# A fused attention, gated mixer and MLP block on one core: warm-up matmuls on TensorE, one more head in the mixer's score banks, and a bank of its own for the fifth transposed tile

### What does this kernel compute?

```python
# attention, masked by blocks of 64 (a query block sees key blocks up to its own)
scores = scale * q @ k.T;  scores[block_i < block_j] = -1e9
attn = exp(scores - rowmax(scores));  attn /= sum(attn) + 1e-9
x = attn @ v                                   # [4, 576, 512] after merging heads
# gated mixer
h = relu(x @ w_in); u, v = halves(h)           # w_in 512 x 1024
v_n = (v - mean(v)) / sqrt(var(v) + 1e-6)
v_s = w_spatial @ v_n + b_spatial              # over the sequence, 576 x 576
y = (u * v_s) @ w_out                          # 512 x 512
# MLP
yn = (y - mean(y)) / sqrt(var(y) + 1e-6) * g_ln
out = y + relu(yn @ w_ch1) @ w_ch2             # 512 -> 2048 -> 512
```

### Which lines change?

TensorE runs ten matmuls of the identity with itself ahead of the first scores, as soon as the identity is built, and six more behind them. Head 8 (the first of the second batch) keeps its second scores in banks 2 and 3 like the heads before it, so that banks 1 and 2 are used from head 9 on. For heads 0 to 7 the transposes of tile 4 go to bank 4, which no mixer group needs before head 8; for all heads ScalarE copies tile 4 in one instruction and no longer in two. The pieces of w_in are loaded and split with the v half first, and fewer of all pieces during heads 0 to 6 (four where there were eight). VectorE makes one low part of x ahead of an `invert` and no longer behind it. In the last batch's mixer the first three units are handled five groups later, and GpSimd waits for the low parts of the normalised v before the first.

```diff
-        pt = place("pt", PT_STEP * (NT - 1) + S)
+        pt = place("pt", PT_STEP * NT + P * (NT - 1))
...
-        def t_place(t):
-            return (0, 0) if t in (3, 1) else (1, KEYS[2] if t == 0 else 0)
+        def t_place(n, t):
+            if t == NT - 1 and n < H:
+                return m_bank[:, 1, 0:NT * LAST]
+            at = KEYS[2] if t == 0 else 0
+            return t_bank[:, 0 if t in (3, 1) else 1, at:at + (t + 1) * ROWS[t]]
...
-            elif t == 4:
+            elif t == 4 and n >= H:
                 pe.wait_ge(t_copied_act, len(ACT_TILES) * n + 2)
+            elif t == 4 and n >= 1:
+                pe.wait_ge(t_copied_act, len(ACT_TILES) * n)
...
         def second_in_mixer(n):
-            return n < H
+            return n <= H
...
                 if g == 0:
-                    eng.wait_ge(exped, NT * H)
+                    eng.wait_ge(exped, NT * (H + 1))
+                else:
+                    eng.wait_ge(t_copied_act, len(ACT_TILES) * H)
                 return
...
-        for k in range(KD):
-            for half in range(2):
+        for half in (1, 0):
+            for k in range(KD):
                 cols = slice(FFH * half, FFH * (half + 1))
...
-        PIECES_PER_HEAD = [2] + [1] * (H - 2) + [0, 2, 2, 1, 2, 2]
-        PIECES_V, PIECES_S = 2 * KD, 2 * KD + NT
+        PIECES_PER_HEAD = [1, 1, 0, 1, 0, 1, 0, 2, 2, 3, 2, 2, 2]
+        PIECES_V, PIECES_U, PIECES_S = KD, 2 * KD, 2 * KD + NT
...
-        UNIT_AFTER = [1, 3, 5, S0 - 1, S0 + 1, S0 + 3, S0 + 5, W0 - 1, W0, W0 + 1]
+        UNIT_AFTER = [U0 + 1, U0 + 3, U0 + 5, S0 - 1, S0 + 1, S0 + 3, S0 + 5, W0 - 1, W0, W0 + 1]
...
                 for f in unit_at(g, 0):
+                    if f == 0:
+                        pool.wait_ge(vn_lo_done, NT * B)
                     scale_unit(f)
...
-                bank, at = t_place(t)
-                src = t_bank[:, bank, at:at + (t + 1) * w].rearrange("p (j q) -> p j q", q=w)
-                if t == NT - 1:
-                    act.activation(pt_rows(t, t), src[:, 0:t, :], ACT.Copy)
-                    act.activation(pt[0:LAST, PT_STEP * t + P * t:PT_STEP * t + S], src[0:LAST, t, :], ACT.Copy
-                                   ).then_inc(t_copied_act, 1)
-                else:
-                    act.activation(pt_rows(t, t + 1), src, ACT.Copy).then_inc(t_copied_act, 1)
+                src = t_place(n, t).rearrange("p (j q) -> p j q", q=w)
+                act.activation(pt_rows(t, t + 1), src, ACT.Copy).then_inc(t_copied_act, 1)
...
-            dve.memset(pt[BLOCK:P, PT_STEP * (NT - 1) + P * (NT - 1):PT_STEP * (NT - 1) + S], 0.0).then_inc(consts_set, 1)
+            dve.memset(m_bank[LAST:P, 1, (NT - 1) * LAST:NT * LAST], 0.0).then_inc(consts_set, 1)
...
                     elif step == 1:
+                        for b, k in x_split_at(n - 1, 3):
+                            split_x(b, k)
                         if n + 1 < HEADS:
                             invert(n + 1, 0)
-                        for b, k in x_split_at(n - 1, 3) + x_split_at(n, 1):
+                        for b, k in x_split_at(n, 1):
                             split_x(b, k)
...
             def score_first(n):
                 pe.wait_ge(q_scaled, n + 1)
-                if 1 <= n <= H:
+                if 1 <= n <= H + 1:
                     pe.wait_ge(exped, NT * (n - 1) + FIRST)
-                elif n > H:
+                elif n > H + 1:
                     pe.wait_ge(exped, NT * n)
...
             def score_second(n):
-                if n >= H:
+                if n > H:
                     pe.wait_ge(exped, NT * n + FIRST)
                 elif n >= 1:
                     pe.wait_ge(exped, NT * n)
...
+            pe.wait_ge(ident_set, 2)
+            def keep_warm(count):
+                for _ in range(count):
+                    pe.matmul(t_bank[:, 0, 0:P], ident[:, :], ident[:, :], start=True, stop=True)
+
+            keep_warm(10)
             pe.wait_ge(masks_set, 5)
             pe.wait_ge(consts_set, 7)
             score_first(0)
             score_second(0)
-            pe.wait_ge(ident_set, 2)
+            keep_warm(6)
```

More of the change, by code:

```diff
@@ L795, in copy_transposed @@
                 dve.tensor_copy(pt_rows(t, t + 1),
-                                t_bank[:, t_place(t)[0], 0:(t + 1) * P].rearrange("p (j q) -> p j q", q=P)
+                                t_place(n, t).rearrange("p (j q) -> p j q", q=P)
                                 ).then_inc(t_copied_dve, 1)
@@ L1011, in transpose_tile @@
                 transposed_free(pe, n, t)
-                bank, at = t_place(t)
+                place = t_place(n, t)
                 for j in range(t + 1):
@@ L1015, in transpose_tile @@
                     c = P_AT[t] + P * j
-                    last = pe.transpose(t_bank[0:k, bank, at + r * j:at + r * (j + 1)], probs[parts(t), n % 2, c:c + k],
+                    last = pe.transpose(place[0:k, r * j:r * (j + 1)], probs[parts(t), n % 2, c:c + k],
                                         ident[parts(t), parts(t)])
@@ L1059, in mixer @@
                 if b == 0 and i == 0:
-                    pe.wait_ge(w_lo_done, PIECES_V if kind in "vu" else PIECES_S if kind == "s" else len(pieces))
+                    pe.wait_ge(w_lo_done, {"v": PIECES_V, "u": PIECES_U, "s": PIECES_S, "w": len(pieces)}[kind])
                 if kind == "v":
```

### Where does the old version spend its time?

How to read it: one execution, slowest core, us unless ns; L and a number is a source line. 1 busy time by engine, 2 the same in 40 slices (tenths; PEclk the granted TensorE clock), 3 DMA queues, 4 the chain that set the end, 5 groups by cost and what they waited for, 6 DMA issues and landing times.

```text
span 836.1 us, 13826 instructions
## 1 busy us (share of the span) xinstructions
PE 814.1 (97%) x5256; PEld 701.2 (84%) x5256; DVE 349.0 (42%) x774; ACT 300.8 (36%) x784; POOL 201.5 (24%) x289
## 2 busy tenths in 40 slices
PE   6879999999999999998999999999999999999998
PEld 4657888778887788877989999999989999999997
DVE  6876745457553755435663231321322313123111
ACT  5875765456554555433542111111111111111110
POOL 4874546323452335312720000000000000000000
PEclk9999999999999999999999999999999999999999
DMA  6542322222123120052460011002003003002001
GB/s 220 165 151 78 116 85 72 94 64 60 61 67 120 40 70 15 26 187 97 127 194 2 1 73 41 1 38 75 0 0 113 0 0 113 0 0 76 0 1 38
DMA packets 37683, 56.06 MB, mean 67 GB/s; under 512 B 2749, under 2 KB 20157, under 8 KB 37630
## 3 DMA queue, kind: packets, MB, share of 16 engines
q1 hardware_dynamic: 37630, 55.34, 20.2%
HBM read 45.90 MB, written 9.44 MB: 66 GB/s over the span
## 4 chain that ended last, share of the span: by engine, by line
PE 87%; issue 5%; DVE 4%; ACT 3%; POOL 1%; DMA 0%; ACTq 0%; DVEq 0%; POOLq 0%
PE psum L1050 23%; PE psum L1052 23%; PE psum L1051 23%; PE psum L971 6%; PE psum L1016 5%; PE psum L1031 3%; PE psum L1036 2%; ACT probs L584 2%; DVE neg_max L776 1%; PE psum L1124 1%; DVE mix_buf L850 1%; DVE vn_r L819 1%; DMA qk_raw<-qk 0%; DVE pt L795 0%; DVE stats L829 0%
## 5 line engine op out<-in xcount | busy, mean ns | idle before, releaser
L942 DVE SCALAR_TENSOR_TENSOR h_r<-psum,h_r 128x384 fp32r<-128x384 f32 x96 | 53.5, 557 | 287.2 <-ACT h_r L742 287.2
L742 ACT ACTIVATE h_r<-psum 128x384 fp32r<-128x384 f32 x96 | 47.2, 492 | 340.0 <-PE psum L1052 340.0
L1050 PE MATMUL psum<-xn_r,units_r 128*128 128x384 f32 x384 | 129.6, 337 | 0.0
L1052 PE MATMUL psum<-xn_r,units_r 128*128 128x384 f32 x384 | 129.4, 337 | 0.0
L1051 PE MATMUL psum<-xn_r,units_r 128*128 128x384 f32 x384 | 128.9, 336 | 0.0
L496 POOL TENSOR_SCALAR probs<-probs,row_inv 128x512 f32<-128x512 f32 (+4 forms) x160 | 96.5, 619 | 117.3 <-DVE row_inv L789 117.3
L1052 PE MATMUL psum<-units_r,h_r 128*128 128x512 f32 x288 | 113.7, 395 | 0.0
L1051 PE MATMUL psum<-units_r,h_r 128*128 128x512 f32 x288 | 113.5, 394 | 0.0
L1050 PE MATMUL psum<-units_r,h_r 128*128 128x512 f32 x288 | 111.9, 389 | 0.0
L776 DVE TENSOR_REDUCE neg_max<-psum 128x1 f32<-128x512 f32 (+4 forms) x160 | 80.9, 539 | 69.7 <-PE psum L971 68.6
L584 ACT ACTIVATE probs<-psum,neg_max 128x512 f32<-128x512 f32 (+4 forms) x160 | 90.0, 567 | 47.5 <-DVE neg_max L776 46.1
(11 more groups left out here) (97 smaller groups left out, 1422.0 us busy)
## 6 DMA issues: line engine op xcount, KB each, us to landing
qk_raw<-qk SPq DMA_DIRECT2D x32, 576.0 KB, 4.0
unit_raw<-w_ch SPq DMA_DIRECT2D x32, 256.0 KB, 3.2
y_norm<-y_scratch SPq DMA_DIRECT2D x6, 768.0 KB, 5.9
y_res<-y_scratch SPq DMA_DIRECT2D x6, 768.0 KB, 4.6
out<-y_res SPq DMA_DIRECT2D x18, 256.0 KB, 2.1
v_raw<-vN SPq DMA_DIRECT2D x16, 256.0 KB, 2.8
y_scratch<-mix_buf SPq DMA_DIRECT2D x16, 256.0 KB, 2.0
w_raw<-w_in SPq DMA_DIRECT2D x8, 256.0 KB, 4.6
```

The costliest lines, as they stand in the source:

```text
L742: act.activation(h_hi[:, f % HR, :], h_bank[:, f % 2, 0:CHUNK], ACT.Relu).then_inc(h_hi_done, 1)
L942: dve.scalar_tensor_tensor(h_lo[:, f % HR, :], h_bank[:, f % 2, 0:CHUNK], 0.0, h_hi[:, f % HR, :].bitcast(F32), ALU.max, ALU.subtract).the ...
L1050: pe.matmul(dst, a_hi, b_hi, start=start, stop=False)
L1052: return pe.matmul(dst, a_lo, b_hi, start=False, stop=stop)
```

### How fast was the old version?

| | |
|---|---|
| median of 3 runs | 837.88 us (836.75 to 838.4) |
| profiled execution | 837.88 us, its span in the profile 836.1 us |
| TensorE busy | 814.1 us, 97% of the span |
| VectorE, ScalarE, GpSimd busy | 42%, 36%, 24% |
| TensorE busy from 0 to 100 us | 85.2 us |
| TensorE busy from 360 to 836 us | 469.4 of 476 us |
| mean granted TensorE clock | 0.996 |

### What was expected?

TensorE was taken as nearly always busy from about 75 us, the first heads as a loop of engines waiting for each other. Terms of 2.8, 2.7, 1.5 and 1 us sum to 8.0 us: 837.9 to 830; predicted 830.3, range 826.8 to 834.5 us.

### What happened to the run time?

Change in run time: -1.1%.

| | before | after |
|---|---|---|
| median | 837.32 us (836.64 to 838.4, 4 runs) | 828.29 us (827.75 to 828.49, 4 runs) |
| ratio, with its 95% interval | | 0.989 (0.9878 to 0.9902) |
| span of the profiled execution | 836.1 us | 826.5 us |
| TensorE busy | 814.1 us, 97% | 814.3 us, 99% |
| TensorE busy from 0 to 100 us | 85.2 us | 91.5 us |

The kernel became 9.0 us faster, 1.1%. TensorE does the same work and 6.2 us of warm-up besides (L1104), and is busy 6.0 us less with the rest, as matmuls at the lower clock take up to twice as long; what went is idle time and time at that clock. The executions of the kernel before fall in two groups some 1.2 us apart, with a mean clock of 0.998 (836.3 to 836.6 us) and of 0.994 to 0.996 (837.2 to 838.1 us), and the profiled one is of the second.

The account below looks back on a forecast made before the run.

Parts of the forecast that it names:

- Idle at the hand-over: Batch hand-over: TensorE's waits of 1.25 and 2.12 us for head 8's exponentials mostly go, as head 8 keeps its banks; 2.8 us.
- head 9's wait would hide behind a product with v and the transposes: Hand-over: head 9 meets the first wait, but behind a whole `attend` and transposes; part of the 2.8 us term.
- The forecast's case for the other side: Hand-over: the gap only moves to head 9, the clock falls there, moved pieces delay mixer groups; 839.5 us; slower given 0.05.
- The clock behind that idle: Behind the hand-over waits, until about 66.4 us: 5.5 us of work at clock 0.50 would take half; 2.7 us.
- The start: First scores and transposes: warmed, the path through maximum, exponential and transpose loses some 1.5 us.
- The loop of the first seven heads: First batch's heads: four pieces fewer, tile 4's single copy and own bank loosen the loop; 1 us counted.
- its unlikely case: The case for the other side, 839.5 us: includes pieces moved to heads 8 to 12 delaying mixer groups by 2 to 3 us.
- The later units: Last batch's mixer: handling the first three units later was counted as nothing.
- the premise that all there was to win lay in the first 70 us: Whole kernel: TensorE is nearly always busy from about 75 us and keeps its work, so any win lies before.

### Why the total came out near the forecast and four of its five parts did not

The kernel became 9.0 us faster, from 837.3 to 828.3 us, by two things that each undo waits of TensorE. In the hand-over from the first batch's attention to the second's, head 8 keeps its second scores in banks of its own; with that alone put back the changed kernel took 831.55 us, so it is worth 3.3 us. In the last batch's mixer the first three MLP units are split five groups later; with that alone put back (and GpSimd's wait for v with it) the kernel took 831.94 us, so it is worth 3.65 us. The forecast was 830.3 us, 7.6 us faster than the 837.9 us known then, from terms that sum to 8.0 us. Direction and range held; the parts did not come out as forecast.

- **Idle at the hand-over, put at 2.8 us: measured 1.2 us.** TensorE had waited 1.25 and 2.12 us for exponentials, and nearly all of it was counted as won. But the change moves one wait from head 8 to head 9: TensorE still stands idle in that turn, for 0.76 us ahead of a product with v and for 1.23 us ahead of the second scores. The failing step was that head 9's wait would hide behind a product with v and the transposes. It does so when ScalarE is free: with eight weight pieces in heads 0 to 6 again, and none at head 7, the wait of 1.23 us was gone. The forecast's case for the other side had the wait move in this way and the clock fall there again; the wait moved, but the clock stayed at 1.00.
- **The clock behind that idle, put at 2.7 us: measured 2.4 us.** TensorE had stood still for 1.25 us, worked for 1.7 us and stood still for 2.12 us; within this second wait, at 59.4 us, the granted clock fell to 0.50, the lower of two levels (1.2 and 2.4 GHz), and stayed there until 66.2 us. With the old waits kept and filled with matmuls that compute nothing, the clock stayed full, the kernel took 829.36 us where the bare waits gave 831.55 us, and the stretch shrank from 14.69 to 12.30 us. The banks brought the time to 828.29 us, so two thirds of what they bring is clock (2.2 of 3.3 us by the medians). This step held, in mechanism and nearly in size. The Trainium skill, "TensorE: Matmul & The Clock Gate", section "What's actually happening", has the array's clock halved when it has been idle and full once it has been busy. The trace agrees: 0.50 behind the waits, 1.00 with them filled.
- **The start, put at 1.5 us for the warm-up: measured 0 in the medians.** Without the warm-up matmuls the kernel took 828.21 us. The reading that the first matmuls ran at half speed was right (twelve scores 1.97 us for 1.08). Two things were missed: ten warm-up matmuls at the slow rate last until 6.1 us and hold back scores that could start at 5.6 us; and what follows the first scores waits for VectorE and ScalarE. In other traces the same warm-up ended sooner: counted from GpSimd's first scaling of q, head 1's first scores came after 4.77 to 5.64 us in the six traces with it, and after 5.51 us in the one without. The traces do show 0.7 us won by head 2, but the kernel without warm-up shows it as well, since its clock rose earlier than in the traced execution of the kernel before. Why it rose earlier after the same 3.36 us of first scores no run tells.
- **The loop of the first seven heads, put at 1 us: measured 1.5 us** (35.94 us from head 2's first scores to head 8's, then 34.41 us). Four weight pieces fewer bring 0.7 us of it. For the other 0.9 us the single copy of tile 4, its own bank and the earlier low part of x remain; they were not separated. ScalarE's wait for that tile's transposes fell from 3.4 to 0.6 us between 8 and 55 us, and was 0.3 us with the old number of pieces, which speaks for the bank and not for the pieces.
- **The pieces as a whole were, as far as the runs tell, a loss.** With the old number of pieces per head the kernel took 827.14 us, 1.15 us less, though the ratios to the kernel before (0.9884 and 0.989) differ by less than their intervals; in the traces it is 0.8 us from head 2 on. Two pieces now stand at head 7, 1.16 us on ScalarE just ahead of the exponentials that the second scores of head 9 need. The forecast had named such a delay only as part of its unlikely case.
- **The later units, put at nothing: measured 3.65 us.** This is the step that failed most, and with it the premise that all there was to win lay in the first 70 us. It rested on TensorE's busy share of 469.4 of 476 us after 360 us, "nearly always busy". The 6.6 us that were missing held two waits of 1.7 us, and the list of TensorE's waits in that stretch names them: ScalarE's copies of v and u out of PSUM. The first was late because VectorE did 1.4 us of unit splits ahead of v's low part, the second because ScalarE did 1.2 us of them ahead of u's copies. GpSimd's scaling of the units beside VectorE also stretches VectorE's instructions (the subtraction that makes v's low part took 1.53 and 2.40 us for 0.68). With only the scaling put back early TensorE waited 0.7 us again and the stretch from the last mixer's first statistics to the MLP's took 42.38 us, where it takes 41.52 us with all of the units late and 45.34 us with all of them early; the median, 828.39 us, does not show it. So the stretching alone is 0.9 us and the splits, alone or together with it, are the larger part. The Trainium skill, "SBUF — State Buffer", section "Who interferes with whom", says that these two engines share a pair of ports under an exclusive lock, and that an instruction of VectorE with two SBUF inputs contends with one of GpSimd that reads SBUF. The subtraction is such an instruction, and its 2.40 us beside GpSimd's scalings for 0.68 us agree with it.

That the total came within 2 us is a balance of errors: 1.6 us too much for the idle time and 1.5 us too much for the warm-up stand against 3.65 us that were left out, and the smaller terms make up part of the rest. The single edits, put back one at a time (banks, units, warm-up, pieces), account for 3.3, 3.65, 0 and -1.15 us, 5.8 of the 9.0 us. Of the other 3.2 us the traces place 0.9 us in the loop and 0.7 us at the start. Another 1.2 us is worked out and not measured: the hand-over took 9.90 us with no piece at head 7 and 11.06 us with two, and putting the old banks back with the two pieces in place does not show that difference. 0.4 us stays without a place, and the kernel before itself varies by 1.2 us with its clock.

### What carries over to other kernels?

Take the busy share of a long stretch away from 100% and look up the few microseconds that are left, by waits; an edit that touches the engines named there is worth pricing even where the share says 99%. When a double-buffered resource is handed over between two phases, ask which later turn inherits the wait and what else stands on its releasing engine's queue just then. Where a wait can't be removed, keeping TensorE busy through it can win back most of what it costs: here 2.2 us, where taking most of the wait away brought 3.3 us. At the start, where others set the pace, it brought nothing in the medians.

### What did the runs show of the hardware?

Two short waits of TensorE, 0.76 and 2.11 us with 1.7 us of work between, were followed by a granted clock of 0.50, and the slower matmuls behind them cost 2.4 us. Filling the waits with thirteen matmuls that nobody reads removed the fall (clock 1.00). The mean clock of the kernel before was 0.994 to 0.996 in some executions and 0.998 in others, with some 1.2 us between them in time: the moments at which the clock changes are not set by the program alone, and a single profile of them is one draw. At the start the row of the granted clock reads 1.00 in every trace, while twelve score matmuls took 1.97 us in one and 1.08 us in another after the same 3.36 us of first ones; there only the durations tell the speed. An instruction of VectorE that took 0.68 us with no scaling beside it took 1.53 and 2.40 us beside one and two scalings on GpSimd.
